# Two expert layers after windowed attention: the first tile is carried through both projections alone, the next expert's weight splits run in two halves behind it, and ScalarE builds a selector before it splits weights

### What is the reference?

```python
def _moe_ref(x, modality_id, w_gate, modality_bias, w1, w2):
    logits = x @ w_gate + modality_bias[modality_id]
    e_idx = np.argmax(logits, axis=1)
    ...                                   # probs = softmax(logits), gate_w = probs of the chosen expert
    for e in range(E):
        mask = e_idx == e
        h = np.maximum(x[mask] @ w1[e], 0.0)
        out[mask] = gate_w[mask, None] * (h @ w2[e])
    return out.astype(np.float32)

def reference(**kwargs):
    attn_out = _attn_ref(**attn_kwargs)
    x = np.ascontiguousarray(attn_out.transpose(0, 2, 1, 3)).reshape(B * S, H * D)
    x = _moe_ref(x=x, **moe_kwargs)
    return _moe2_ref(x=x, **moe2_kwargs)  # second layer: each expert takes 384 rows
```

### What was edited?

On PE, the first tile's hidden rows are transposed and its down projection is done before tile 1's up projection. ACT takes the high part of tile 0's hidden rows ahead of expert 1's splits, and these are cut into four w1 units before tile 1's step and four w2 units after it. DVE follows the same order, with tile 0's scaling (and the wait for the second gate's weights) ahead of the splits. ACT builds its third of the selector before it waits for the attention rows' stores and splits weights. A few constants of the routing move, on DVE, from before the last sequence's attention to its end, ahead of the wait for its logits.

```diff
--- before.py
+++ after.py
@@ -406,7 +406,7 @@
             chain(nc.vector.tensor_tensor(onehot_out, iota, index.unsqueeze(2).to_broadcast([P, cols, E]),
                                           ALU.is_equal))
 
-        def attention_steps(eng, unit, route=None, between=None):
+        def attention_steps(eng, unit, route=None):
 
 
             for n in range(LEAD):
@@ -420,8 +420,6 @@
 
             with eng.Fori(0, B - 1) as b:
                 element(b, lambda f, m, *args: f(b, *args))
-            if between:
-                between()
             element(B - 1, lambda f, m, *args: f(B - 1, *args) if m < UNITS else None)
 
         block = ctx.enter_context(nc.Block(no_gpsimd_drain=True))
@@ -888,8 +886,10 @@
             up(0, 0, 0, 0, 0)
             up(0, 0, 0, 0, 1)
             transpose_x(0, 1)
+            transpose_h(0, 0)
+            down(0, 0, 0, 0)
             pe.wait_ge(table_ready, 1)
-            step1(1)
+            step1(1, prev=False)
             step1(2)
             tiles = Index(pe.value_load(tab[0:1, T_N, 0:1], min_val=NT - 3, max_val=MAXT - 3), 3)
             with pe.Fori(0, MAXT - 4) as k:
@@ -1142,32 +1142,30 @@
                 if cur and nxt:
                     x_hi(st, i + 1)
 
+            act.wait_ge(select_ready, 1)
+            nc.scalar.activation(sel[:, :, 1, :], sel[:, :, 0, :], ACT.Copy, scale=iota_p[:, 0:1]).then_inc(select_ready, 1)
             for stored in x_stored:
                 act.wait_ge(stored, 16 * (B + 1))
-            for u in range(W1U):
-                split_hi(0, u, 0, 0)
-            act.wait_ge(select_ready, 1)
-            nc.scalar.activation(sel[:, :, 1, :], sel[:, :, 0, :], ACT.Copy, scale=iota_p[:, 0:1]).then_inc(select_ready, 1)
-            for u in range(W1U, W1U + 2):
+            for u in range(W1U + W2U):
                 split_hi(0, u, 0, 0)
             x_hi(0, 0)
-            for u in range(W1U + 2, W1U + W2U):
-                split_hi(0, u, 0, 0)
-            act.wait_ge(table_ready, 1)
-
-            def split_next(i):
+
+            def split_next(i, units=range(W1U + W2U)):
 
                 with act.If(act.value_load(tab[0:1, T_SPLIT, bass.ds(val(i), 1)], min_val=0, max_val=1) > 0):
                     g = act.value_load(tab[0:1, T_GRP, bass.ds(val(i), 1)], min_val=0, max_val=E - 1)
                     par = act.value_load(tab[0:1, T_PAR, bass.ds(val(i), 1)], min_val=0, max_val=1)
                     act.wait_ge(down_done[0], val(i))
                     np_ = act.snap(1 - par, min_val=0, max_val=1)
-                    for u in range(W1U + W2U):
+                    for u in units:
                         split_hi(0, u, g + 1, np_)
 
             step(0, 0, prev=False)
-            split_next(0)
-            step(0, 1)
+            h_hi(0, 0)
+            act.wait_ge(table_ready, 1)
+            split_next(0, range(W1U))
+            step(0, 1, prev=False)
+            split_next(0, range(W1U, W1U + W2U))
             split_next(1)
             step(0, 2)
             split_next(2)
@@ -1340,8 +1338,18 @@
                 if n == 4:
                     token_biases()
 
+            def constants():
+                dve.wait_ge(const_ready, 3)
+                vec.memset(one_row[:, :], 1.0).then_inc(route_consts, 1)
+                vec.tensor_scalar(negpad[:, :], pad_row[:, :], -1.0, None, ALU.mult).then_inc(route_consts, 1)
+                vec.tensor_scalar(tile_row[:, :], iota_t[:, :], float(P), None, ALU.mult).then_inc(route_consts, 1)
+                for t in range(STEPS):
+                    vec.tensor_scalar(digits[:, t, :], digits[:, t, :], 28 - 4 * t, None, ALU.logical_shift_left).then_inc(route_consts, 1)
+
             def route_shift(b):
                 chain.start(pre + per * b)
+                if isinstance(b, int):
+                    constants()
 
                 dve.wait_ge(logits_out, PU * (b + 1))
                 chain(vec.tensor_tensor(lg[:, 0:QT, :], logits[:, :, :],
@@ -1364,15 +1372,7 @@
                 vec.nop().then_inc(x_ready, 1)
                 assert chain.n == per, (chain.n, per)
 
-            def constants():
-                dve.wait_ge(const_ready, 3)
-                vec.memset(one_row[:, :], 1.0).then_inc(route_consts, 1)
-                vec.tensor_scalar(negpad[:, :], pad_row[:, :], -1.0, None, ALU.mult).then_inc(route_consts, 1)
-                vec.tensor_scalar(tile_row[:, :], iota_t[:, :], float(P), None, ALU.mult).then_inc(route_consts, 1)
-                for t in range(STEPS):
-                    vec.tensor_scalar(digits[:, t, :], digits[:, t, :], 28 - 4 * t, None, ALU.logical_shift_left).then_inc(route_consts, 1)
-
-            attention_steps(dve, unit, {UNITS + LEAD - 2: route_shift, UNITS + LEAD - 1: route}, constants)
+            attention_steps(dve, unit, {UNITS + LEAD - 2: route_shift, UNITS + LEAD - 1: route})
             dve.wait_ge(route_consts, 3 + STEPS)
 
 
@@ -1523,23 +1523,35 @@
                 split_lo(0, u, 0, 0)
             x_lo(0, 0, first=True)
             build_tables()
-            for u in range(W1U, W1U + 2):
+            for u in range(W1U, W1U + W2U - 1):
                 split_lo(0, u, 0, 0)
 
-            def split_next(i):
+            def split_next(i, units=range(W1U + W2U)):
                 with dve.If(dve.value_load(tab[0:1, T_SPLIT, bass.ds(val(i), 1)], min_val=0, max_val=1) > 0):
                     g = dve.value_load(tab[0:1, T_GRP, bass.ds(val(i), 1)], min_val=0, max_val=E - 1)
                     par = dve.value_load(tab[0:1, T_PAR, bass.ds(val(i), 1)], min_val=0, max_val=1)
                     np_ = dve.snap(1 - par, min_val=0, max_val=1)
-                    for u in range(W1U + W2U):
+                    for u in units:
                         split_lo(0, u, g + 1, np_)
 
-            step(0, 0, prev=False, prev2=False)
-            for u in range(W1U + 2, W1U + W2U):
-                split_lo(0, u, 0, 0)
-            split_next(0)
+            def next_gates(i):
+                dve.wait_ge(xlo_done[0], val(i + 2))
+                chain(vec.tensor_copy(gates[:, 0:1], gates[:, 1:2]))
+                chain(vec.tensor_copy(gates[:, 1:2], gates[:, 2:3]))
+
+            x_lo(0, 1)
+            split_lo(0, W1U + W2U - 1, 0, 0)
+            next_gates(0)
+            h_lo(0, 0)
             dve.wait_ge(gate_loaded, 16)
-            step(0, 1, prev2=False)
+            dve.wait_ge(down_done[0], 1)
+            ts(y[:, 0:DM], bank[5][:, :], gates[:, 0:1], None, ALU.mult).then_inc(y_done[0], 1)
+            split_next(0, range(W1U))
+            x_lo(0, 2)
+            dve.wait_ge(y_done[0], 1)
+            next_gates(1)
+            split_next(0, range(W1U, W1U + W2U))
+            second_logits(0, range(SOON))
             split_next(1)
             step(0, 2)
             split_next(2)
```

### Where does the old version spend its time?

How to read it: one execution, slowest core, us unless ns; L and a number is a source line. 1 busy time by engine, 2 the same in 40 slices (tenths; PEclk the granted TensorE clock), 3 DMA queues, 4 the chain that set the end, 5 groups by cost and what they waited for, 6 DMA issues and landing times.

```text
span 1030.4 us, 21157 instructions
## 1 busy us (share of the span) xinstructions
PE 885.5 (86%) x7011; PEld 721.8 (70%) x7012; DVE 670.9 (65%) x1938; ACT 308.0 (30%) x630; POOL 286.1 (28%) x390
## 2 busy tenths in 40 slices
PE   4899999954499999999999832798989898988998
PEld 3787777743388888888887722677777777777887
DVE  5767574756566666666666668777777778774450
ACT  3554444434322222222222201323232323234331
POOL 5843333201012211221111105060606060606321
PEclk9999998975799999999999955799999999999999
DMA  9895867481501111111110105142424232336120
GB/s 186 120 186 119 163 107 154 106 232 33 173 21 41 41 45 48 41 41 42 43 48 31 25 12 186 57 150 89 144 98 139 98 131 107 120 113 215 72 62 31
DMA packets 46140, 99.75 MB, mean 97 GB/s; under 512 B 7264, under 2 KB 19600, under 8 KB 45952
## 3 DMA queue, kind: packets, MB, share of 16 engines
q1 hardware_dynamic: 27344, 61.64, 21.2%
q0 software_dynamic: 8048, 26.30, 8.6%
q10 hardware_dynamic: 10688, 11.01, 5.3%
HBM read 79.33 MB, written 19.61 MB: 96 GB/s over the span
## 4 chain that ended last, share of the span: by engine, by line
PE 63%; DVE 19%; DMA 6%; issue 5%; POOL 4%; ACT 3%; DVEq 0%; ACTq 0%; POOLq 0%; SPq 0%
PE bank L824 27%; PE bank L967 9%; PE bank L981 8%; DMA q_eye<-in_q 3%; PE bank L732 3%; POOL slot_hot L678 3%; PE bank L713 2%; PE bank L929 2%; PE bank L773 2%; PE bank L852 2%; DVE w_low L1749 2%; PE bank L750 2%; DVE xl L1753 1%; PE bank L722 1%; ACT xh L1105 1%
## 5 line engine op out<-in xcount | busy, mean ns | idle before, releaser
L1492 DVE SCALAR_TENSOR_TENSOR bank<-y,wg 128x512 f32<-128x512 f32 x192 | 126.8, 724 | 4.9 <-ACT y L1185 2.2
L678 POOL TENSOR_SCALAR slot_hot<-iota_l,mlo 128x128 bf16<-128x128 f32 x96 | 72.0, 765 | 197.4 <-DVE mlo L1721 197.4
L967 PE MATMUL bank<-xh,w_high 128*128 128x384 f32 x256 | 91.9, 359 | 20.6 <-DVE hl L1739 13.4
L824 PE MATMUL bank<-w_high,hh 128*128 x192 | 79.3, 413 | 12.7 <-DVE hl L1481 12.7
L824 PE MATMUL bank<-w_high,xh 128*128 (+1 forms) x200 | 83.1, 416 | 6.0 <-DVE gates L1474 3.3
L624 POOL DMA_INDIRECT y_rows<-y,sidx x24 | 24.0, 1001 | 231.0 <-DVE bank L1492 231.0
L967 PE MATMUL bank<-xh,w_low 128*128 128x384 f32 x256 | 86.7, 339 | 0.0
L967 PE MATMUL bank<-xl,w_high 128*128 128x384 f32 x256 | 86.6, 338 | 0.0
L1105 ACT ACTIVATE hh<-bank 128x512 fp32r<-128x512 f32 x48 | 26.1, 596 | 200.2 <-PE bank L852 200.2
L981 PE MATMUL bank<-w_high,hh 128*128 128x512 f32 x192 | 83.1, 433 | 0.0
L824 PE MATMUL bank<-w_low,xh 128*128 (+1 forms) x200 | 80.5, 402 | 0.0
(11 more groups left out here) (313 smaller groups left out, 1901.2 us busy)
## 6 DMA issues: line engine op xcount, KB each, us to landing
w_landed<-in_moe_w SPq DMA_DIRECT2D x16, 2048.0 KB, 10.8
va<-in_v_win SPq DMA_DIRECT2D x16, 585.0 KB, 6.3
raw_w<-in_moe_w SPq DMA_DIRECT2D x4, 2048.0 KB, 12.2
k_raw<-in_k SPq DMA_DIRECT2D x16, 384.0 KB, 9.7
q_eye<-in_q ACTq DMA_DIRECT2D x16, 384.0 KB, 7.2
x_rows<-x ACTq DMA_DIRECT2D x12, 384.0 KB, 12.5
wg<-in_moe_w_gate SPq DMA_DIRECT2D x1, 2048.0 KB, 27.8
x_rows<-x SPq DMA_DIRECT2D x4, 387.0 KB, 8.7
```

The costliest lines, as they stand in the source:

```text
L678: last = g.tensor_scalar(slot_hot[:, j, :], iota_l[:, :], mlo[:, j:j + 1], None, ALU.is_equal)
L824: last_mm[0] = mm(ps, lhs[a][:, c, :], rhs[b](c), start=c == 0 and t == 0, stop=c == n - 1 and t == 2)
L967: last = mm(bank[fc % 2][:, 0:CAP], w[:, q % 2, c, f], a[:, c, :], start=c == 0 and t == 0, stop=c == KC - 1 and t == 2)
L1492: stt(bank[6 + e % 2][:, :], y[:, 0:DM], 1.0, wg2[:, e, :], ALU.mult, ALU.mult, accum_out=y[:, DM + e:DM + e + 1]).then_inc(l2_out, 1)
```

### What were the times without the change?

| what | value |
|---|---|
| time, median of 3 | 1034.5 us (1026.83 to 1037.01) |
| the profiled execution: time, span | 1032.35 us, 1030.4 us |
| PE busy | 885.5 us, 86% of the span |
| DVE busy | 670.9 us, 65% |
| ACT busy | 308.0 us, 30% |
| POOL busy | 286.1 us, 28% |
| mean granted clock of PE | 0.936 |
| chain that ended last | PE 63%, DVE 19%, DMA 6%, issue 5%, POOL 4%, ACT 3% |

### What did the forecast say?

PE mostly waits between attention and the steady tiles, then runs full from about 285 us until the first layer ends, so shortened waits should last: 1034.5 - 12.0 (3.4 of it the list) - 0.5 (constants) = 1022 us, range 1015 to 1029.

### What happened to the run time?

Change in run time: -0.59%.

| | before | after |
|---|---|---|
| time, median of 20 runs | 1030.55 us (1026.04 to 1037.01) | 1025.08 us (1018.53 to 1034.81) |
| ratio after / before | | 0.9941, 95% interval 0.9921 to 0.9960 |
| profiled execution: time, span | 1032.35, 1030.4 us | 1026.22, 1024.3 us |
| PE busy, mean granted clock | 885.5 us, 0.936 | 889.9 us, 0.940 |

The change makes the kernel 0.6% faster, about 6 us. The time lies inside the forecast range of 1015 to 1029 us, but the gain is half of the 12.5 us that was forecast. The forecast started from 1034.5 us, the median of 3 runs; over 20 runs the kernel before takes 1030.55 us.

A forecast was written before the change was run, and what follows sets the result against it.

The forecast's parts named there:

- the 12.5 us that was forecast: Whole kernel: 12.0 us from the entry of the first expert layer plus 0.5 for the constants, 1034.5 to 1022 us.
- the 12.0: First layer's entry: tile 1's down projection ends at 287.4 instead of 299.4 us, 3.4 of the 12.0 from the list.
- The list, forecast 3.4 us: PE's list matmuls: with ACT's selector first, list done near 236.1 instead of 239.5, gather and tile 0's up projection 3.4 earlier.
- Tile 0's down projection freed from the next expert's load: PE's 12.69 us wait: tile 0's hidden parts depend on no load; down projection at 258.5 to 264 instead of starting 278.45.
- So I expect it to hold through them: PE's clock stays 1.00 through gaps of about 3.4, 1.6 and 2.5 us, as after four idle microseconds before.
- A down projection at full clock, sized 5.5 and 5.4 us: PE: tile 0's down projection at 258.5 to 264 us, tile 1's from about 282 to 287.4.
- DVE's way to tile 1's hidden lows: DVE's w2 lows, five gate products and hidden lows put tile 1's down projection at about 282 us.
- The rival (PE gaps stretch, the clock falls, the time ends at 1039 us): DVE's longer order stretches gaps; three projections at half rate, some 5.5 us more each, or 16; slower by over 1%: 0.04.
- The gain lasts to the end: PE runs full from about 285 us until the first layer ends, so time won before should last to the end.
- The constants, 0 to 1 us: Routing constants moved into DVE's idle time before the last logits: 0 to 1 us more, counted as 0.5.
- The chance of 0.68: Whole kernel faster by over 1%: 0.68; within 1%: 0.28.

### Why was the prediction half right?

The main cause of the gain: PE waits less at the entry of the first expert layer. The row list comes 3.3 us sooner, and behind it the waits of 1.83 and 12.69 us (before tile 1's up projection and before tile 0's down projection) became three of 3.57, 2.46 and 4.85 us, which is 3.6 us less. That is 6.9 us; about 1.0 goes back, 0.9 of it because the down projections of tiles 0 and 1 both run partly at half clock where only tile 0's did (8.5 and 5.9 us before, 7.5 and 7.7 after). The traces show 5.9 us from DVE's first operation on the last logits to the scaling of tile 1's output, the times 0.6% or about 6 us. The main cause of its being half the forecast: the forecast let the clock hold through the shorter waits, and its fall cost 3.3 us of the 12.0; another 1.9 us went to a longer wait, and 1.0 to two projections sized too short.

Times from DVE's first operation on the last logits, forecast and changed kernel:

| | forecast | measured | late by | added in this step |
|---|---|---|---|---|
| list read | 14.6 | 14.8 | 0.2 | |
| tile 0's down projection starts | 37.0 | 36.4 | -0.6 | -0.8 |
| it ends | 42.5 | 43.95 | 1.45 | 2.0: 1.5 half clock, 0.5 size |
| tile 2's up projection starts | 50.5 | 52.3 | 1.8 | 0.4 |
| tile 1's down projection starts | 60.5 | 64.4 | 3.9 | 2.1: 1.9 of it longer wait |
| it ends | 65.9 | 72.1 | 6.2 | 2.3: 1.8 half clock, 0.5 size |

- **The list, forecast 3.4 us.** Right. It came 3.26 us sooner, held by DVE's one-hot pieces as said. With ACT's earlier selector as the only edit, the stage from the last logits to tile 1's output was 3.94 us shorter.
- **Tile 0's down projection freed from the next expert's load.** Right in mechanism: it started 36.4 us after the last logits, before it had been 57.0 (278.45 less 221.49). With the new order and the selector where it was, the stage was 2.96 us shorter.
- **"So I expect it to hold through them" (the clock, through PE waits of 3.4, 1.6 and 2.5 us).** This is the step that failed. The waits were 3.57, 2.46 and 4.85 us, and the clock was at 0.50 behind the first (about 256 to 258 us) and from the third on (280 to 286). The two down projections took 7.5 and 7.7 us, and at full clock they take 6.0 and 5.9: 3.3 us. The evidence, a clock of 1.00 four microseconds into an idle stretch, was read wrongly: the clock answers late. A wait that is over before the clock moves is still paid for, by the matmuls behind it. With unused matmuls filling the first and third wait both down projections ran at 1.00 and in 6.0 and 5.9 us, and the total ratio to before was 0.9917 in place of 0.9941; the intervals (0.9889 to 0.9945 and 0.9921 to 0.9960) overlap, the trace (2.78 us less in the stage, though the unused matmuls held up the second projection by 0.6) decides. The Trainium skill, "TensorE: Matmul & The Clock Gate", section "What's actually happening", says that the array's clock is gated by how busy PE has been recently, with half rate as the default; the rows agree, with 1.00 and 0.50 as the two levels and the fall behind the waits.
- **A down projection at full clock, sized 5.5 and 5.4 us.** Mis-sized by 1.0 us for the two. In the kernel before tile 1's took 5.9 us at a clock of 1.00.
- **DVE's way to tile 1's hidden lows, mis-sized by 1.9 us.** The forecast counted splits, gate products and lows, and nothing between them. Each half of the splits begins with a branch and three reads of tables into registers: 1.98 us of DVE without a busy instruction ahead of the w1 half, and 2.43 us ahead of the w2 half, in which ACT had its own reads. Cutting the splits in two pays this twice. Without reads and branch these two idle times were 0 and 0.17 us, the w2 lows started 3.0 us sooner and the wait of 4.85 us was 2.55, where the forecast said 2.5 (its own times left 3.0). The Trainium skill, "Advanced Engine Details and Errata", section "Control Flow Timing", gives about 108 ns for a compare and branch. As an estimate by that figure, the branch would be a small part of the 1.98 us; no run here took the reads and the branch apart.
- **The proof of the account.** With the branches and table reads gone, the same stretch took 68.75 us. With all three waits filled as well, it took 65.58 us (forecast 65.9), the clock stayed at 1.00 from 244 to 300 us, and the total ratio to before was 0.9916 (0.9885 to 0.9947). The match is a little closer than the forecast earned: the two projections took 1.0 us more than it gave them, and they started 0.7 and 0.8 us sooner.
- **The rival (PE gaps stretch, the clock falls, the time ends at 1039 us).** Its mechanism came true in two of three projections; its price did not. It was put at 5.5 us for each projection, as if all of it ran at half rate, and cost 1.5 and 1.8, since the clock was back at 1.00 after 8 or 9 of the 24 matmuls had run at half rate.
- **The gain lasts to the end.** Mostly right. PE is busy 100.00 of 100 us from 300 to 400 and again to 500 in both kernels, and tile 1's 9.57 us of absolute lead is 9.52 at the last tile (587.88 and 578.36). The second layer then took 442.5 us before and 445.9 after in these two executions. Other kernels with the same second layer took from 440.6 to 445.6, with stretches of clock at 0.91 in different places, so this is read as spread between executions; it isn't shown that the change has no part in it.
- **The constants, 0 to 1 us.** Not settled. On DVE they had taken 0.84 us in the last sequence's attention (1.41 us from one operation to the next, 0.57 without them), but DVE waits for the last logits behind it. From the place where they had stood to the first operation on the last logits it took 26.46 and 28.58 us in the two kernels that left them there, and 26.15 to 28.15 in the six with the constants moved. So a gain of some tenths isn't clear of the spread. The 3.7 us by which the changed kernel's attention ended sooner aren't theirs: it was already 3.4 us ahead before that place.

The chance of 0.68 for a gain of over 1% rested on the clock holding; with the 6.2 us of the table in it the sum of the stage would have been 5.8 us. That the time still lies inside 1015 to 1029 us owes something to luck: the range was laid around a time of before that was 4 us too high, and 12.5 us less than 1030.55 would have been 1018.

One thing more was seen on the way. Moving tile 1's low parts ahead of the gate products took the 4.85 us wait away, and PE ended tile 1's down projection about 5.5 us sooner. But the products, now behind, held back the store of tile 0's output, and tile 1's scaling waited for it some 2.7 us. PE then waited 2.49 us one tile later and lost its clock there: 2.79 us won at tile 1, 1.16 left at tile 2.

### What carries over to other kernels?

When a long wait of PE is cut into short ones, price the first matmuls behind each of them at half the clock until a row shows otherwise: here 1.5 and 1.8 us for projections of 24 matmuls. A clock that reads 1.00 during a wait says nothing about the work after it. And when a guarded block is split in two, its branch and its table reads are paid twice, so count them in the queue of the engine that is waited for.

### What did the runs show of the hardware?

- The clock's answer to a wait comes late and isn't the same each time. In the changed kernel it fell some 5 us after PE fell idle at the first wait (idle from about 250.6, longer matmuls from 255.4) and some 2 us after at the third (idle from about 277.3, 0.84 in the stretch from 278 to 280). It fell to 0.50 behind waits of 3.57 us and 2.49 us. Behind the wait of 2.46 us before tile 2's up projection it held at 1.00 in the changed kernel, and fell to 0.51 and 0.50 in the kernels with the other two waits filled and with the low parts moved. Behind a wait of 1.83 us it held at 1.00 in the kernel before, and fell to 0.50 in the one with the selector alone moved (258 to 260 us of its trace). What decides it these runs don't show.
- With 18 unused bf16 matmuls of 384 columns, 3.09 us of PE, in the wait of 3.57 us the clock stayed at 1.00 behind it; without them it fell to 0.50.
- A branch with three table reads ahead of a block took about 2 us on DVE (1.98 us, and none without them).
- The transfer of 4 MB of weights ran at about 400 GB/s from 252 to 262 us, beside PE's down projection, with the clock at 0.50 in one kernel and at 1.00 in the one with filler: the load was not what lowered it.
